# A mixture-of-experts kernel with 18 weight slots for its second mixture, and a later turn of the gathered rows

### Which function is being tuned?

```python
x = attention(q, k, v)                       # softmax(q k^T / 8) v within chunks of 64 rows; (2304, 512)
e = argmax(x @ w_gate); gate = softmax(x @ w_gate)[e] * sigmoid((x @ w_output_gate)[e])
x = gate * (relu(x @ w1[e]) @ w2[e])         # first mixture
e = argmax(x @ moe2_w_gate); gate = softmax(x @ moe2_w_gate)[e]
out = gate * (relu(x @ w1b[e]) @ w2b[e])     # second mixture, at most 576 tokens of an expert, the others 0
```

### Which lines change?

- `wh` and `wl` get 18 slots, placed over buffers of the attention. The first mixture uses 16 of them, as before; the last two of each hold the rows of the second gate (`gate_rows`), which were a buffer of their own, and are loaded earlier. The second mixture uses all 18 in turn, with the waits and the schedule moved by two pieces.
- In the second mixture the rows of tile g+2 are turned between the halves of the second product, and VectorE scales tile g-1 before it writes the next gather's index and splits the rows.
- Tile 1's rows get a buffer of their own (`second_rows`), are turned between the halves of tile 0's first product and split before its second relu.
- TensorE waits for the low parts piece by piece instead of four or eight at once.
- The first four pieces are loaded and split two attention tiles earlier (`LAG` 14). ScalarE begins with an exponential of its own, and the loads of the first gates come after its second transposed copy.
- GpSimd's order in a step is as before: first splits, scatter, gather, remaining splits.

```diff
     EARLY = PX
-    LAG = 16
+    LAG = 14
     SKIP = 4096
+    SLOTS = 2 * PX + 2
     SCALE = float(DH) ** -0.5
     assert S % CHUNK == 0 and N % (2 * P) == 0 and D == BANK and DH == CHUNK and F == 2 * BANK
-    assert SKIP > N
+    assert SKIP > N and E * D == 4 * PIECE and E * PX % SLOTS + 8 == SLOTS
...
-        wh = sb("wh", [P, 2 * PX, PIECE], F32R)
-        wl = sb("wl", [P, 2 * PX, PIECE], F32R)
         gidx = sb("gidx", [P, 1], I32)
...
+            early("wh_room", [P, 2 * PX, PIECE], F32R)
+            qin = early("qin", [P, QS, G, 2, 2, DH])
+            early("wl_room", [P, 2 * PX, PIECE], F32R)
+            xrow = early("xrow", [P, XS, G, 2, DH])
+            pT = early("pT", [P, G, P])
             vin = early("vin", [P, VS, 2, G, DH + 1])
-            qin = early("qin", [P, QS, G, 2, 2, DH])
             kin = early("kin", [P, QS, G, 2, 2, DH])
...
             kT = early("kT", [P, G, 2 * P])
-            pT = early("pT", [P, G, P])
             shifted = early("shifted", [P, G, 2, CHUNK])
             probs = early("probs", [P, G, 2, CHUNK])
-            xrow = early("xrow", [P, XS, G, 2, DH])
             lgT = early("lgT", [P, P])
+        wh = sb("wh", [P, SLOTS, PIECE], F32R)
+        wl = sb("wl", [P, SLOTS, PIECE], F32R)
         with ExitStack() as routing:
...
         hTl = sb("hTl", [P, FC, P], F32R)
+        with ExitStack() as head:
+            second_rows = head.enter_context(nc.sbuf_tensor("second_rows", [P, 2, D], F32R))
         unread = sb("unread", [P, 2, D])
...
+        def gate_rows(half):
+            return (wh, wl)[half][:, 2 * PX:SLOTS, :].rearrange("p a f -> p (a f)").bitcast(F32)
         def at(x, g):
...
             return b45[:, bass.ds(eng.snap((j % 2) * BANK), BANK)]
+        def split_rows(j):
+            if isinstance(j, int) and j == 1:
+                return [second_rows[:, n, :].rearrange("p (c t) -> p c t", c=DC) for n in range(2)]
+            return xTh[:, :, :], xTl[:, :, :]
...
             x1_tiles = x1.rearrange("(t p) d -> t p d", p=P)
-            def low_parts(c, slot):
+            def low_parts(c, slot, m=0):
...
                 if isinstance(c, int):
-                    w = c % (2 * PX)
+                    w = c % (2 * PX) if m == 0 else (c - E * PX) % SLOTS
                     src, high, low = ring[:, slot], wh[:, w], wl[:, w]
                 else:
-                    one = bass.ds(c % (2 * PX), 1)
+                    one = bass.ds(c % (2 * PX) if m == 0 else (c + 8) % SLOTS, 1)
                     src, high, low = ring[:, bass.ds(slot, 1), :], wh[:, one, :], wl[:, one, :]
...
-                def step(g, ahead=True, first=False):
+                def step(g, ahead=True, first=False, m=m):
...
                         scatter(g - 2)
-                    split(lo, middle)
+                    split(m, lo, middle)
                     if reached(g, 2) and not first:
...
                         gather(g + 3)
-                    split(middle, hi)
+                    split(m, middle, hi)
...
         def _(act):
-            act.wait_ge(k_in[0], 16)
-            act.dma_start(wgate1[:, :, 0:E], wg1.rearrange("(c p) e -> p c e", p=P)).then_inc(s_w, 16)
-            act.dma_start(wgate1[:, :, E:2 * E], wog1.rearrange("(c p) e -> p c e", p=P)).then_inc(s_w, 16)
-            act.dma_start(cap_i[:, :], cap.partition_broadcast(P)).then_inc(s_w, 16)
+            act.wait_ge(s_const, 1)
+            nc.scalar.activation(gate[:, 0:1], zeros[:, 0:1], ACT.Exp)
...
                     last.then_inc(even_here, 1)
+                if t == -2:
+                    act.dma_start(wgate1[:, :, 0:E], wg1.rearrange("(c p) e -> p c e", p=P)).then_inc(s_w, 16)
+                    act.dma_start(wgate1[:, :, E:2 * E], wog1.rearrange("(c p) e -> p c e", p=P)).then_inc(s_w, 16)
+                    act.dma_start(cap_i[:, :], cap.partition_broadcast(P)).then_inc(s_w, 16)
                 if 0 <= t < NT - 1:
...
-            def round_expert(m, e, used, between=None):
+            def round_expert(m, e, used, between=None, earlier=None):
...
                         between()
-                    if i == 0:
+                    if i == 0 and earlier is None:
                         act.wait_ge(h1_done[mixture], last)
-                    if i == PW:
+                    if i == PW and earlier is None:
+                        act.wait_ge(y_done[mixture], last)
+                    if i == 0 and earlier is not None and not isinstance(e, int):
+                        act.wait_ge(y_done[mixture], earlier)
+                    if i == SLOTS - 2 * PX and earlier is not None:
+                        act.wait_ge(h1_done[mixture], last)
+                    if i == PW + SLOTS - 2 * PX and earlier is not None:
                         act.wait_ge(y_done[mixture], last)
                     act.wait_ge(piece_in[i % RING], e * (16 * PX // RING) + 16 * (i // RING + 1 + PX // RING * E * m))
-                    dst = wh[:, e * PX + i] if isinstance(e, int) else (
-                        wh[:, bass.ds((e % 2) * PX + i, 1), :].rearrange("p a f -> p (a f)"))
+                    if isinstance(e, int):
+                        dst = wh[:, (e * PX + i) % SLOTS]
+                    else:
+                        one = bass.ds((e % 2) * PX + i if m == 0 else (e * PX + i) % SLOTS, 1)
+                        dst = wh[:, one, :].rearrange("p a f -> p (a f)")
                     nc.scalar.copy(dst, ring[:, i % RING]).then_inc(wh_here, 1)
...
+            act.wait_ge(lg_done, NT)
+            for u in range(XS):
+                act.wait_ge(x_out[u], 16 * (NT // XS))
+            for half in range(2):
+                act.dma_start(gate_rows(half), wg2[half * E // 2:(half + 1) * E // 2].rearrange("e d -> (e d)").unsqueeze(0)
+                              .partition_broadcast(P)).then_inc(wg2_in, 16)
+            act.dma_start(wgate2[:, :, :], wg2_cols.rearrange("(c p) e -> p c e", p=P)).then_inc(wg2_in, 16)
             exponentials(0)
...
                 round_first(i)
-            act.wait_ge(routed, 1)
-            for u in range(XS):
-                act.wait_ge(x_out[u], 16 * (NT // XS))
-            act.dma_start(wg2_rows[:, :, :].rearrange("p e d -> p (e d)"),
-                          wg2.rearrange("e d -> (e d)").unsqueeze(0).partition_broadcast(P)).then_inc(wg2_in, 16)
-            act.dma_start(wgate2[:, :, :], wg2_cols.rearrange("(c p) e -> p c e", p=P)).then_inc(wg2_in, 16)
             for i in range(FIRST + RING, 2 * PX):
...
             act.wait_ge(routed, 2)
-            with act.Fori(2, E) as e:
-                round_expert(1, e, (1, last_tile(act, e - 2, 1)))
+            round_expert(1, 2, (1, last_tile(act, 0, 1)), earlier=0)
+            with act.Fori(3, E) as e:
+                round_expert(1, e, (1, last_tile(act, e - 2, 1)), earlier=last_tile(act, e - 3, 1))
...
                 link(nc.vector.tensor_tensor(near[:, 0:MT], near[:, 0:MT], soon[:, 0:MT], ALU.add))
-                link(nc.vector.tensor_scalar(near[:, 0:MT], near[:, 0:MT], float(PW), float(PX + PW + m * E * PX),
+                link(nc.vector.tensor_scalar(near[:, 0:MT], near[:, 0:MT], float(PW), float(PX + PW + m * (E * PX + SLOTS - 2 * PX)),
                                              ALU.mult, ALU.add))
...
                     rows = ps_xT[:, :].rearrange("p (c t) -> p c t", c=DC)
+                    high, low = split_rows(j)
                     dve.wait_ge(xT_done[m], j + 1)
-                    if reached(j, 1):
+                    if reached(j, 2):
                         dve.wait_ge(h1_done[m], j)
-                    nc.vector.tensor_copy(xTh[:, :, :], rows).then_inc(xTh_here[m], 1)
+                    nc.vector.tensor_copy(high, rows).then_inc(xTh_here[m], 1)
                     dve.wait_ge(xTh_here[m], j + 1)
-                    nc.vector.tensor_tensor(xTl[:, :, :], rows, xTh[:, :, :].bitcast(F32), ALU.subtract).then_inc(xT_here[m], 1)
+                    nc.vector.tensor_tensor(low, rows, high.bitcast(F32), ALU.subtract).then_inc(xT_here[m], 1)
...
                         relu(0, 0)
+                        x_split(1)
                         relu(0, 1)
-                        x_split(1)
                         if m == 0:
...
                         return
+                    if m == 1 and reached(g, 1):
+                        scaled(g - 1)
                     next_rows(g + 3)
                     x_split(g + 2)
+                    if m == 1:
+                        return
                     if reached(g, 1):
-                        if m == 0:
-                            next_logits(g - 1, range(E // 2, E))
+                        next_logits(g - 1, range(E // 2, E))
                         scaled(g - 1)
                     elif m == 0:
-                        dve.wait_ge(wg2_in, 32)
+                        dve.wait_ge(wg2_in, 48)
...
                     e = pe.value_load(at(owner[m], j)[0:1, :], min_val=0, max_val=E - 1)
```

(45 more changed lines are left out.)

### What did one profiled run look like?

How to read it: one execution, slowest core, us unless ns; L and a number is a source line. 1 busy time by engine, 2 the same in 40 slices (tenths; PEclk the granted TensorE clock), 3 DMA queues, 4 the chain that set the end, 5 groups by cost and what they waited for, 6 DMA issues and landing times.

```text
span 663.2 us, 15074 instructions
## 1 busy us (share of the span) xinstructions
PE 619.5 (93%) x4226; PEld 499.5 (75%) x4227; DVE 440.2 (66%) x1005; ACT 187.4 (28%) x241; POOL 404.7 (61%) x274
## 2 busy tenths in 40 slices
PE   6998949999999999999999799999999999999595
PEld 5776735788888888888888577888888888888484
DVE  4998857568979999978999654444543454543242
ACT  3776742222231222224323102022024300223320
POOL 1110163995697539798996218573576772469964
PEclk8999975999999999999999869999999999999898
DMA  9999784797466235566564214442444542246631
GB/s 207 235 248 233 199 257 114 257 330 278 162 215 218 95 115 191 164 221 214 195 219 156 69 34 159 160 141 68 164 130 154 198 136 94 65 152 218 211 122 41
DMA packets 81999, 113.35 MB, mean 171 GB/s; under 512 B 30553, under 2 KB 48985, under 8 KB 81840
## 3 DMA queue, kind: packets, MB, share of 16 engines
q1 hardware_dynamic: 67616, 86.00, 42.9%
q0 software_dynamic: 7840, 24.64, 10.9%
q10 hardware_dynamic: 6512, 2.30, 1.3%
HBM read 94.05 MB, written 20.08 MB: 172 GB/s over the span
## 4 chain that ended last, share of the span: by engine, by line
PE 72%; issue 6%; DMA 6%; POOL 5%; DVE 5%; ACT 3%; POOLq 1%; ACTq 0%; DVEq 0%; SPq 0%
PE b L1207 18%; PE b L1208 17%; PE b L1209 17%; POOL wl L468 5%; PE b L1229 4%; DMA ring<-in_moe_w 3%; PE b L1202 2%; PE b L1111 2%; PE b L1089 2%; PE b L1152 2%; PE b L1099 2%; DMA out<-y,sidx 1%; DMA x<-y,sidx 1%; PE b L1131 1%; ACT wh L671 1%
## 5 line engine op out<-in xcount | busy, mean ns | idle before, releaser
L468 POOL TENSOR_TENSOR wl<-ring,wh (+1 forms) x128 | 303.1, 2400 | 25.0 <-ACT wh L671 20.8
L671 ACT CAST wh<-ring 128x1024 f32 (+1 forms) x112 | 113.3, 1049 | 376.5 <-PE b L1209 242.0
L1207 PE MATMUL b<-wh,hTh 128*128 x328 | 132.9, 405 | 3.3 <-POOL wl L468 3.3
L1207 PE MATMUL b<-wh,xTh 128*128 x320 | 130.0, 406 | 1.8 <-issue 1.8
L1209 PE MATMUL b<-wl,hTh 128*128 x328 | 129.1, 394 | 0.0
L1208 PE MATMUL b<-wh,hTl 128*128 x328 | 128.7, 393 | 0.0
L1208 PE MATMUL b<-wh,xTl 128*128 x320 | 127.5, 398 | 0.0
L1209 PE MATMUL b<-wl,xTh 128*128 x320 | 126.0, 394 | 0.0
L994 DVE SCALAR_TENSOR_TENSOR unread<-b,gates,wg_rows 128x512 f32<-128x512 f32 x144 | 99.3, 745 | 0.0
L900 DVE TENSOR_SCALAR h<-b 128x512 f32<-128x512 f32 x80 | 55.3, 695 | 58.2 <-PE b L1209 57.8
L924 DVE CAST hTh<-b 128x512 fp32r<-128x512 f32 x80 | 51.5, 684 | 42.0 <-PE b L1229 40.0
(11 more groups left out here) (178 smaller groups left out, 655.5 us busy)
## 6 DMA issues: line engine op xcount, KB each, us to landing
ring<-in_moe_w SPq DMA_DIRECT2D x128, 512.0 KB, 3.4
vin<-in_v SPq DMA_DIRECT2D x72, 64.0 KB, 4.2
x<-xrow POOLq DMA_DIRECT2D x18, 256.0 KB, 4.6
out<-zeros SPq DMA_DIRECT2D x18, 256.0 KB, 3.8
qin<-in_q SPq DMA_DIRECT2D x6, 512.0 KB, 6.3
kin<-in_k SPq DMA_DIRECT2D x6, 512.0 KB, 6.1
wg_rows<-in_moe_w_gate ACTq DMA_DIRECT2D x1, 2048.0 KB, 7.1
qin<-in_q SPq DMA_DIRECT2D x2, 384.0 KB, 5.3
```

Source lines behind the costliest of these rows:

```text
L468: nc.gpsimd.tensor_tensor(low, src, high.bitcast(F32), ALU.subtract).then_inc(wl_here, 1)
L671: nc.scalar.copy(dst, ring[:, i % RING]).then_inc(wh_here, 1)
L1207: nc.tensor.matmul(dst, high, weights(wh, *wt), start=start, stop=False)
```

### How long did it take before?

| what | value |
|---|---|
| time, median of 3 runs (lowest to highest) | 663.73 us (663.38 to 665.51) |
| the profiled execution's own time | 665.01 us |
| its span | 663.2 us |
| mean granted TensorE clock | 0.956 of full speed |
| TensorE matmul busy | 619.5 us, 93% |
| VectorE busy | 440.2 us, 66% |
| GpSimd busy | 404.7 us, 61% |
| ScalarE busy | 187.4 us, 28% |

### What happened to the run time?

The kernel now needs 5.6% more time.

The changed kernel takes 701.11 us (700.18 to 702.67), the kernel before 664.27 us in the same comparison: ratio 1.0556, 95% interval 1.0526 to 1.0585. It is 37 us slower. The profiled execution took 702.67 us, with a span of 700.9 us.

The account below looks back on a forecast made before the run. TensorE was taken to set the pace until about 588 us, then weight supply; 663.7 - 12 (end of the second mixture) - 1.5 (step 0 of the mixtures) = 650.2 us, 8 times in 10 between 646 and 656.

Parts of the forecast that it names:

- the crowded end: Second mixture after about 588 us: weight supply takes over from TensorE as pace setter; the change was to gain 12 us there.
- two splits fewer: Crowded end of the second mixture: two pieces go ahead, so two splits of 2.38 us leave, 4.8 us less for GpSimd.
- waiting for weights piece by piece: End of the second mixture: takes most of the last second product from behind the last split; no separate size given.
- 12 us gained: End of the second mixture: products end near 646 us instead of 658.3, with at most 14 us possible.
- The strongest way to a slower end: Second mixture: late gather index makes each crowded step wait 2 us more, earlier loads disturb the attention; 667 us.
- the later turn: Second mixture: turning rows inside the second product allows a late gather about 2.8 us more (12 products of 0.23 us).
- the 650.2 forecast: Whole kernel: 663.7 - 12 - 1.5 = 650.2 us, 8 times in 10 between 646 and 656.
- 1.5 us were expected from step 0: Step 0 of each mixture: splitting tile 1 before the second relu removes a 0.88 us issue gap, 1.5 us in all.
- The attention was expected to break even: Start: exponential table and moved loads may give 0.5 us; earlier weight loads under the attention (LAG 14) may cost as much.

### Why was the prediction wrong?

**The main cause.** In the second mixture the change moves VectorE's scaling of tile g-1 in front of the next gather's index and the split of the turned rows. The scaling has one output buffer, so it waits until the scatter before has landed, and GpSimd issues that scatter behind four weight splits of 2.4 us, once behind eight. TensorE's next product and GpSimd's next gather so come to hang on it: a loop of 18.0 us against a step of 12.5 us. TensorE waited 39.6 us in ten waits for the low parts of its rows, and products behind the stalls ran at a lower granted clock (13 us more busy time in this mixture, at a mean clock of 0.92 instead of 0.98). With that one order put back the kernel took 656.4 us instead of 701.1; the kernel before with that one order changed took 694.9 us instead of 662.6.

**The step that failed.** The prediction took its sum from the crowded end of the second mixture, the last 50 us, where GpSimd is late: steps of 12.5 us until 588 us, then relief by two splits fewer, by turning (transposing) the gathered rows later and by waiting for weights piece by piece, 12 us gained. It took the 12.5 us of the steps before for granted, although the change reordered an engine in each of them. The strongest way to a slower end named the right parts (the gather behind four splits and the scatter, its index behind the scaled rows and the later turn), but priced them at 2 us in each crowded step and 667 us in all, and left out that the rows' split stands behind the same scaling. What had to be added up was the whole circle from index to index: gather 1 us, four splits 9.45 us, scatter to landing 4.85 us, scaling, index and what lies between, 18.0 us. The trace of the kernel before held the warning: VectorE waited 57.2 us for scatters in that mixture, harmless until 613 us only because the scaling was last in its step.

**The later turn of the rows.** It was to allow a late gather 2.8 us more. It did not help: with VectorE's old order the late and the early turn took 656.4 us each. It took away a wait of 6.2 us for gathered rows, but in its place TensorE waited 8.2 us for hidden values, whose split stood behind the scaling and so behind the same late scatter. Inside the closed loop it did harm: the index is written after the turn, and with the early turn the changed kernel took 685.9 us, 15 us less.

**Two more slots and the piecewise waits.** They were to take 4.8 us of splits and most of the last second product off the end. With the scatter issued ahead of the splits, 16 slots gave 650.9 us and whole waits 648.8 us against 649.4 us: neither has an effect that can be measured there. Without the earlier scatter they were not tried one by one. With VectorE's old order put back alone, the stretch behind the long step at the end took 23.4 us instead of the 27.7 of the kernel before, and the last run of splits was two long instead of four; so some 4 us of the relief may be theirs, which is not shown.

**The crowded end.** The prediction read it as a shortage of split weights. With the scatter moved ahead of the first splits the kernel took 649.4 us, and its second mixture 252.8 us of span instead of 264.1. That this is close to the 650.2 forecast is luck in part: it takes an edit that the prediction did not have. The long step at the end, 22.0 us before, stayed at 23.0 us with VectorE's old order alone, and fell to 16.8 us when the scatter went ahead of the splits as well (656.4 to 651.2 us, on two chips; their ratios to the kernel before, 0.989 and 0.980, lie outside each other's intervals). With VectorE's old order alone the weights that the waiting product needs were done by 612.7 us; it waited until 624.91 for hidden values, which VectorE held back behind a scatter issued after eight splits in a row. In the kernel before, TensorE waited there 6.1 us for a gather issued right behind that scatter. So it was not split weights that TensorE lacked in the long step, but what GpSimd issued behind the splits.

**The start.** 1.5 us were expected from step 0 of the two mixtures, by splitting the rows of tile 1 earlier. Step 0 of the second mixture did shrink, from 13.8 to 12.8 us, that of the first from 13.8 to 13.3. The attention was expected to break even. It gave more, for a reason not in the prediction: with the first four weight pieces loaded two tiles earlier, no weight split runs beside the first routing operations. Put two tiles later again, the first mixture started 2.4 us later.

### What carries over to other kernels?

Before an instruction that waits for a transfer is moved ahead on an engine, list what will stand behind it, and follow those results until they come back to that transfer; if the way round is longer than a step, the steps become as long as the way round, whatever the engines' busy shares say. A wait that costs nothing because it stands last is the first thing to look at when an order changes. If the new order is wanted, issue the transfer as soon as its data are there: the same order with the scatter ahead of the weight splits took 649.4 us instead of 701.1. And where a wait is put down to the work that ended last before it, check that the waiting instruction needs that work: a wait of 8.2 us named a split of weights that its product did not use.

### What did the hardware show that was not expected?

A VectorE operation beside GpSimd's weight splits can take several times as long: 1.59 us instead of 0.28 and 2.08 us instead of 0.40, each ending within 0.3 us after the end of a split of 2.35 us. It is as if held until the split is done, not slowed. A reduction between them, with one input, took 0.30 us in both cases. The Trainium skill, page "SBUF — State Buffer", section "Who interferes with whom", says that a VectorE instruction with two SBUF inputs contends with a GpSimd instruction that reads SBUF, and calls the pair of ports that they share "an exclusive lock"; this case's trace agrees for the comparison with two inputs (2.08 us) and for the reduction (0.30 us). The first of the held operations (1.59 us) has one input; why it was held no run here shows.

A stall costs more than its length: after 4.60 us in which TensorE was busy for 0.96 us, the granted clock was 0.64 over the next 7.80 us. Over the second mixture TensorE was busy 13 us longer for the same products, beside 29.5 us more of idle time.
